# One weight product for both batches, its result copied by transfers, and all down weights split by ScalarE and VectorE

## The edit

Each weight block is multiplied once with a left side that holds both batches (16 products in place of 32): partitions 0 to 63 of the result are batch 0's high and low halves, 64 to 127 those of batch 1. VectorE writes it into the second half of G. Eight transfers, two for each four products, copy partitions 0 to 63 to both halves of batch 0's region, and one transfer more repeats batch 1's. GpSimd converts no down weights of the second MoE; ScalarE and VectorE do all eight, the first two ahead of G. The raw weights use other buffers and another order of loads. The places of the router's work change, and in the filling steps the first router's products stand ahead of the first units.

```diff
@@ -237,30 +237,28 @@
 
         W1B_FROM = 3
 
-        POOL_W2B = (6, 7, 5, 4)
-        W2B_FROM = 1
+        assert NB == 2 and 2 * NB * M == P
+        NG = 2 * NE
+        GROUP = 4
 
         def w1a_raw(e):
 
-            return (stage[:, 0, :], stage[:, 1, :], *(a[:, :].bitcast(f32) for a in halves))[e % 4]
+            return (*(a[:, :].bitcast(f32) for a in halves), stage[:, 0, :], stage[:, 1, :])[e % 4]
 
         def w2b_raw(e):
 
-            return spare[:, e % 2, :] if e in POOL_W2B else w2s[:, e % 2, :]
-
-        def w2b_turn(k):
-
-            e = k // 4 - W2B_FROM
-            return e if k % 4 == 3 and 0 <= e < NE - len(POOL_W2B) else None
-
-        ACT_EARLY = {11: (4,), 16: (8,), 17: (11,)}
-        DVE_EARLY = {2: (2, 3, 4), 14: (5, 6), 15: (7,), 16: (8, 9), 20: (10,), 21: (11, 12)}
-        PE_EARLY = {10: (0,), 13: (5,), 18: (8,)}
-
-        ACT_FILL = {NF + 1: (4,), NF + 5: (8, 11)}
-        DVE_FILL = {NF: (1,), NF + 1: (2,), NF + 2: (3,), NF + 3: (4,), NF + 4: (5, 6, 8, 9), NF + 5: (7,),
-                    NF + 7: (10, 11, 12)}
-        PE_FILL = {NF + 3: (5,), NF + 6: (8,)}
+            return (spare[:, 0, :], spare[:, 1, :], w2s[:, 0, :], w2s[:, 1, :])[e % 4]
+
+        W2B_AT = {3: (2,), 5: (3,), 7: (4,), 13: (5,), NG - 1: (6, 7)}
+
+        ACT_EARLY = {8: (4,), 11: (8,), 12: (11,)}
+        DVE_EARLY = {2: (2, 3, 4), 9: (5, 6), 10: (7,), 11: (8, 9), 13: (10,), 14: (11, 12)}
+        PE_EARLY = {7: (0,), 9: (5,), 12: (8,)}
+
+        ACT_FILL = {-2: {0: (4,), NF + 4: (8,), NF + 5: (11,)}, -1: {NF + 1: (4,), NF + 4: (8,), NF + 5: (11,)}}
+        DVE_FILL = {NF: (1,), NF + 1: (2, 3), NF + 2: (4, 5, 6), NF + 3: (7,), NF + 4: (8, 9), NF + 5: (10,),
+                    NF + 6: (11, 12)}
+        PE_FILL = {NF + 2: (5,), NF + 4: (8,)}
 
         def filling(tasks, places):
 
...
             def load_w1a(e):
-                if e < 2:
+                if 2 <= e < 4:
+                    sp.wait_ge(s["w_lo_ready"], e + 3)
+                if e >= 4:
+                    sp.wait_ge(s["g_product"], 2 * (e - 3))
+                sp.dma_start(w1a_raw(e), w1a[e, :, :]).then_inc(s[f"w1a_loaded{e}"], 16)
+
+            def load_w2b(e):
+                if 2 <= e < 4:
                     sp.wait_ge(s["w_lo_ready"], e + 5)
                 if e >= 4:
-                    sp.wait_ge(s["g_product"], 4 * (e - 3))
-                sp.dma_start(w1a_raw(e), w1a[e, :, :]).then_inc(s[f"w1a_loaded{e}"], 16)
-
-            def load_w2b(e):
-                if e < 2:
-                    sp.wait_ge(s["w_lo_ready"], e + 7)
-                elif e < 4:
-                    sp.wait_ge(s["w2b_lo_ready"], e - 1)
-                elif POOL_W2B.index(e) >= 2:
-                    sp.wait_ge(s["w2b_steps"], 3 * (POOL_W2B.index(e) - 1))
+                    sp.wait_ge(s["w2b_lo_ready"], e - 3)
                 sp.dma_start(w2b_raw(e).rearrange("p (f c) -> p f c", c=C),
                              w2b[e, :, :].rearrange("(f p) c -> p f c", p=P)).then_inc(s[f"w2b_loaded{e}"], 16)
 
-            load_w2b(6)
-            load_w2b(7)
-            load_w1a(2)
-            load_w1a(3)
+            def first_half(g):
+
+                return G[0:P // 2, NE * F + g * GROUP * 512:NE * F + (g + 1) * GROUP * 512]
+
+            def copy_group(g):
+                sp.wait_ge(s["g_ready"], NB + GROUP * (g + 1))
+                for rows in (slice(0, P // 2), slice(P // 2, P)):
+                    sp.dma_start(G[rows, g * GROUP * 512:(g + 1) * GROUP * 512], first_half(g)).then_inc(
+                        s["g_copied"], 16)
+
+            def repeat_second():
+                sp.wait_ge(s["g_copied"], 16 * 2 * (NG // GROUP))
+                sp.dma_start(G[0:P // 2, NE * F:GSZ], G[P // 2:P, NE * F:GSZ]).then_inc(s["g_repeated"], 16)
+
             sp.wait_ge(s["x_stored0"], 16)
             load(0)
             load_w1a(0)
             load_w1a(1)
+            load_w2b(0)
+            load_w2b(1)
+            load_w1a(2)
+            load_w1a(3)
             for slot in range(XT_N):
                 sp.wait_ge(s[f"x_stored{slot}"], 16 * len(range(slot, NQ, XT_N)))
-            load_w2b(0)
-            load_w2b(1)
+            load_w2b(2)
+            load_w2b(3)
             turn(0)
             sp.wait_ge(s["chunk_scores"], 1)
             load(1)
             load_w1a(4)
-            load_w2b(5)
             load_w2b(4)
             load_w1a(5)
-            load_w2b(2)
             load_w1a(6)
-            load_w2b(3)
+            load_w2b(5)
+            copy_group(0)
+            load_w1a(7)
+            load_w2b(6)
+            copy_group(1)
+            load_w2b(7)
             sp.wait_ge(s["chunk_scores"], 2)
             load(2)
-            load_w1a(7)
+            copy_group(2)
             turn(1)
+            copy_group(3)
+            repeat_second()
             sp.sem_inc(s["out_free"], 1)
             for c in range(-1, NCH):
                 sp_step(c)
...
-            def convert_down(e):
-                hi, lo, a = high_low(gp, "w2", W2B, e, w2b_raw(e))
-                k = 3 * POOL_W2B.index(e)
-                gp.wait_ge(s[f"w2b_loaded{e}"], 16)
-                nc.gpsimd.tensor_scalar(w2b_raw(e), w2b_raw(e), S_W, None, ALU.mult).then_inc(s["w2b_steps"], 1)
-                gp.wait_ge(s["w2b_steps"], k + 1)
-                nc.gpsimd.tensor_copy(hi, a).then_inc(s["w2b_steps"], 1)
-                gp.wait_ge(s["w2b_steps"], k + 2)
-                nc.gpsimd.tensor_tensor(lo, a, hi, ALU.subtract).then_inc(s["w2b_steps"], 1)
-
-            def gp_step(c, between=()):
...
-            convert_down(6)
-            convert_down(7)
-            gp_step(-3, (5,))
-            gp_step(-2, (4,))
-            all_steps(gp, lambda c: None if isinstance(c, int) and c == -2 else gp_step(c))
+            gp_step(-3)
+            all_steps(gp, gp_step)
 
 
...
@@ -779,14 +779,16 @@
 
             act.sem_inc(s["result_ready"], 1)
             one, two = act_step(-4, True), act_step(-3, True)
-            for k in range(NB + 4 * NE):
+            for slot in range(XT_N):
+                act.wait_ge(s[f"x_stored{slot}"], 16 * len(range(slot, NQ, XT_N)))
+            high_down(0)
+            high_down(1)
+            run(one, [11])
+            for k in range(NB + NG):
                 high_g(k)
-                if k == NB - 1:
-                    run(one, [11])
-                if k >= NB:
-                    run(two, ACT_EARLY.get(k - NB, ()))
-                    if w2b_turn(k - NB) is not None:
-                        high_down(w2b_turn(k - NB))
+                run(two, ACT_EARLY.get(k - NB, ()))
+                for e in W2B_AT.get(k - NB, ()):
+                    high_down(e)
             act.wait_ge(s["pads_cleared"], 1)
             load_flags(-3)
...
-                    e, b, q = (k - NB) // 4, (k - NB) % 4 // 2, (k - NB) % 2
-                    o = G[:, (b * NE + e) * F + q * 512:(b * NE + e) * F + (q + 1) * 512]
+                    o = G[:, NE * F + (k - NB) * 512:NE * F + (k - NB + 1) * 512]
                     hi, product = tmp16[:, k % 3, :], gbank(k)[:, :]
                 nc.vector.scalar_tensor_tensor(o, hi, negm[:, 0:1], product, ALU.mult, ALU.add).then_inc(
...
-            for k in range(NB + 4 * NE):
+            run(one, (8, 9))
+            low_down(0)
+            low_down(1)
+            for k in range(NB + NG):
                 low_g(k)
-                if k == 0:
-                    run(one, (8, 9))
-                if k >= NB:
-                    run(two, DVE_EARLY.get(k - NB, ()))
-                    if w2b_turn(k - NB) is not None:
-                        low_down(w2b_turn(k - NB))
-            v.wait_ge(s["g_ready"], NB + 4 * NE)
+                run(two, DVE_EARLY.get(k - NB, ()))
+                for e in W2B_AT.get(k - NB, ()):
+                    low_down(e)
+            v.wait_ge(s["g_ready"], NB + NG)
             load_flags(-3)
             all_steps(v, dve_step)
...
@@ -1335,11 +1336,11 @@
                    stop=True).then_inc(s["pe_setup_steps"], 1)
 
             def g_products(k):
-                e, b, q = (k - NB) // 4, (k - NB) % 4 // 2, (k - NB) % 2
+                e, q = (k - NB) // 2, (k - NB) % 2
                 pe.wait_ge(s[f"w1a_loaded{e}"], 16)
                 if k >= 4:
                     pe.wait_ge(s["g_ready"], k - 3)
-                mm(gbank(k)[:, :], HTr[:, b, :, :].rearrange("c r m -> c (r m)"),
+                mm(gbank(k)[:, :], HTr[:, :, :, :].rearrange("c b r m -> c (b r m)")[:, 2 * M:6 * M],
                    w1a_raw(e)[:, q * 512:q * 512 + 512], start=True, stop=True).then_inc(s["g_product"], 1)
 
...
@@ -1524,8 +1525,9 @@
                             us += plan(NF, layer1(pe.snap(re1, min_val=0, max_val=(NE - 1) * 2 * F), True))
                         if l1 and not l2:
                             late = filling(tasks, PE_FILL)
-                            late[15] = [lambda: pe.reg_add(npas, npas, n), lambda: load_flags(c)]
```

(32 more changed lines are left out.)

## The computation

```python
x (2, 11456, 128); inducing (32, 128); each MoE: w1 (8, 128, 1024), w2 (8, 1024, 128)

def mab(q, kv):
    s = scale * (q @ kv.transpose(0, 2, 1))
    s = s - s.max(-1, keepdims=True)
    a = np.exp(s)
    a /= a.sum(-1, keepdims=True) + 1e-09
    return a @ kv
h = mab(I, x)              # (2, 32, 128)
x = mab(x, h)              # then as (22912, 128)

# moe 1: logits from the normed x and expert_emb / tau; moe 2: x @ w_gate + modality_bias[modality_id]
expert_idx = np.argmax(logits, axis=1)
gate_w = softmax(logits)[np.arange(N), expert_idx]
for e in range(E):
    mask = expert_idx == e
    h = np.maximum(x[mask] @ w1[e], 0.0)
    out[mask] = gate_w[mask, None] * (h @ w2[e])
```

## Where the time went without the edit

| what | value |
|---|---|
| median of 3 runs | 1038.17 us (1036.72 to 1042.94) |
| the profiled execution | 1042.04 us, its span 1040.2 us, granted clock 0.973 |
| busy | PE 967.7, DVE 763.3, ACT 663.8, POOL 227.3 us |

### Its profile

How to read it: one execution, slowest core, us unless ns; L and a number is a source line. 1 busy time by engine, 2 the same in 40 slices (tenths; PEclk the granted TensorE clock), 3 DMA queues, 4 the chain that set the end, 5 groups by cost and what they waited for, 6 DMA issues and landing times.

```text
span 1040.2 us, 27223 instructions
## 1 busy us (share of the span) xinstructions
PE 967.7 (93%) x6367; PEld 500.5 (48%) x6367; DVE 763.3 (73%) x2217; ACT 663.8 (64%) x1618; POOL 227.3 (22%) x449
## 2 busy tenths in 40 slices
PE   7665886999999999999999999999999999999886
PEld 5453332555555555555555555555555555555443
DVE  5676875777878878778787787877878878778663
ACT  5453643667666766666666666667666766667553
POOL 6874421111121111111111211111121111111100
PEclk9898887999999999999999999999999999999999
DMA  9998600011011110110101101011011110110000
GB/s 342 386 398 290 187 19 22 26 31 43 25 45 29 28 46 25 42 33 25 50 25 40 35 25 49 25 31 44 25 45 29 28 46 25 42 33 25 19 23 22
DMA packets 66552, 70.99 MB, mean 68 GB/s; under 512 B 33326, under 2 KB 55638, under 8 KB 65225
## 3 DMA queue, kind: packets, MB, share of 16 engines
q1 hardware_dynamic: 66505, 70.41, 21.8%
HBM read 40.81 MB, written 23.55 MB: 62 GB/s over the span
## 4 chain that ended last, share of the span: by engine, by line
PE 86%; DMA 5%; DVE 3%; issue 3%; ACT 2%; POOL 1%; SPq 0%; ACTq 0%; DVEq 0%
PE y L1403 45%; PE up L1429 23%; PE up L1416 8%; DMA GW<-in_x 4%; PE y L1483 2%; PE up L1342 1%; PE TB L1445 1%; PE TB L1469 1%; PE SM L1457 1%; PE up L1262 1%; DVE hlo L968 1%; DMA spare<-in_moe_w 1%; PE y L1295 1%; PE y L1342 0%; PE TB L1251 0%
## 5 line engine op out<-in xcount | busy, mean ns | idle before, releaser
L968 DVE SCALAR_TENSOR_TENSOR hlo<-up,hhi 128x500 f16<-128x500 f32 x736 | 493.5, 671 | 177.5 <-ACT hhi L678 171.0
L678 ACT ACTIVATE hhi<-up 128x500 f16<-128x500 f32 x736 | 430.0, 586 | 216.7 <-PE up L1429 131.6
L1429 PE MATMUL up<-ytb,W1B 128*128 (+1 forms) x1104 | 274.2, 378 | 15.6 <-issue 13.4
L1403 PE MATMUL y<-hhi,W2A 128*128 128x500 f16 x736 | 217.0, 376 | 5.9 <-DVE hlo L968 5.9
L1403 PE MATMUL y<-hhi,GW 128*128 128x500 f16 x736 | 215.6, 374 | 0.7 <-DVE hlo L968 0.4
L1429 PEld LDWEIGHTS up<-ytb,W1B 128*128 x1104 | 108.1, 98 | 150.8 <-issue 40.9
L1416 PE MATMUL up<-E4T,GW 128*128 (+1 forms) x368 | 138.7, 380 | 3.0 <-DVE GW L943 2.2
L1403 PE MATMUL y<-hlo,W2A 128*128 128x500 f16 x368 | 138.2, 376 | 0.0
L1403 PE MATMUL y<-hlo,GW 128*128 128x500 f16 x368 | 137.5, 374 | 0.0
L1403 PEld LDWEIGHTS y<-hhi,W2A 128*128 x736 | 68.2, 97 | 73.4 <-issue 20.9
L1403 PEld LDWEIGHTS y<-hhi,GW 128*128 x736 | 66.6, 97 | 60.4 <-issue 8.2
(11 more groups left out here) (175 smaller groups left out, 1044.1 us busy)
## 6 DMA issues: line engine op xcount, KB each, us to landing
xth<-x_turned SPq DMA_DIRECT2D x46, 250.0 KB, 2.8
out<-yout SPq DMA_DIRECT2D x46, 250.0 KB
GW<-in_x SPq DMA_DIRECT2D x10, 1024.0 KB, 10.3
x_turned<-GW SPq DMA_DIRECT2D x10, 1000.0 KB, 9.5
wraw<-in_moe_w SPq DMA_DIRECT2D x16, 512.0 KB, 10.9
W1B<-in_moe_w SPq DMA_DIRECT2D x8, 512.0 KB, 11.3
spare<-in_moe_w SPq DMA_DIRECT2D x4, 512.0 KB, 6.4
x_turned<-GW SPq DMA_DIRECT2D x2, 750.0 KB, 7.2
```

Of the source, the lines that this page charges most:

```text
L678: nc.scalar.activation(hhi[:, (u % UP) * CT:(u % UP + 1) * CT], ups[u % UP][:, 0:CT], ACT.Relu).then_inc(s["hi_done"], 1)
L968: nc.vector.scalar_tensor_tensor(hlo[:, o:o + CT], ups[u % UP][:, 0:CT], 0.0, hhi[:, o:o + CT], ALU.max, ALU.subtract).then_inc(s["lo_done ...
L1403: ins = mm(y[:, 0:CT], W[:, bass.ds(woff + (fb * 2 * C + o), C)], h[:, k * CT:(k + 1) * CT], start=opens and fb == 0 and n == 0, stop=fb = ...
L1429: ins = mm(ups[k][:, 0:CT], W1B[:, bass.ds(woff + (wl * F + fb * P), P)], ytb[:, bass.ds(yoff + yl * CW, CT)], start=n == 0, stop=n == 2)
```

## On the chip

Change in run time: -0.51%.

The changed kernel takes 1034.89 us (median of 8 runs, 1031.46 to 1038.73) against 1039.7 us before (8 runs, 1036.72 to 1042.94). The ratio is 0.9949, with a 95% interval of 0.9932 to 0.9966: some 5 us faster, where 15 were forecast. The profiled execution took 1031.46 us, its span 1029.7 us.

What follows compares the result with a forecast made beforehand. VectorE was taken to pace the G stage, all on the path: 40.5 to about 27.5 us with the copy gains 13, the filling steps 2, the start nothing; 1038.2 - 15 = 1023 us, 1014 to 1030 in 8 cases of 10.

Steps and rivals of the forecast that it cites:

- The G stage: Set-up before the filling steps, first weight product to last G copy, paced by VectorE: from 40.5 to about 24.5 us.
- The copies of G: Ahead of the first filling step, copying G to the other partitions adds 2.9 us, by the 250 KB transfer.
- The start of the stage: Ahead of the G stage, HT's cast falls from 2.09 to some 0.3 us; down weights 0 and 1 offset it.
- The filling steps: Two steps between G stage and steady loop: the router ahead of the units shortens each by about 1 us.
- The strongest way to the other side: G copies queue behind loads and transpose, router waits for weights in both filling steps: 15 us lost and 2 more, 1040 us.

## Review

### Why the prediction of 1023 us was wrong

The kernel was predicted to gain 15 us (1014 to 1030 us, faster by over 1%) and gained some 5 (1034.89 us against 1039.7; ratio 0.9949 [0.9932, 0.9966]). The main cause is one term: the transfers that copy G to the other partitions. The first filling step starts 9.9 us after G is complete, 0.7 us before the change; so they add 9.2 us, where 2.9 us had been put. With the transfers and the wait left out the kernel took 1024.23 us, ratio 0.9856: the loop started 9.6 us earlier, and the ratios differ by 0.93%. The second miss is in the filling steps, 1.3 us lost where 2 had been forecast as gained.

- **The G stage (right).** Forecast: from 40.5 to about 24.5 us, as VectorE writes 16 blocks in place of 32, takes on more down weights and no longer waits for GpSimd. The trace shows 23.6 us, from the first weight product to the last write of G, with VectorE busy 21.3 of them; seven kernels with this stage took 23.6 to 25.4 us. Of the waits that fell away, GpSimd's was the small one: VectorE waited 1.0 us for it before the change, and 4.9 us for ScalarE's high halves, now 1.7.
- **The copies of G (the step that failed).** Forecast: "A copy of G to the other partitions then stands ahead of the first filling step: by the 250 KB transfer 2.9 us". The mechanism was right, its size was not. The 2.9 us were the median of eight loads of x, of which the five issued from 145 us on, where the DMA share was about 0.1, landed in 2.8 to 2.9 us and the three earlier ones in 3.2, 4.4 and 6.5. At the end of the G stage it is two transfers of 256 KB, issued behind a load of down weights, a load of x, the previous two copies and a transpose, in a stretch in which the DMA is over 90% busy. They landed 8.09 us after the last issue, and all eight copies took 9.0 us in the median; with 0.9 MB less of down weights to load they landed in 4.40 us, and the kernel took 1031.01 us, ratio 0.9924 [0.9901, 0.9946]. So the parts of the 6.3 us are seen: 3.7 us of contention with weight loads, 1.5 us by which the pair took more than one load of x even with the fewer loads, and about 1 us from G to the last issue. Even 2.9 us would not have been had from faster copies alone: the transpose of router weights, which the first products of the step need as well, landed 6.6 us after G was complete. To issue these copies ahead of the transpose changed nothing (ratio 0.9948): TensorE then waited for the transpose.
- **The start of the stage (right in its parts).** The cast of HT fell from 2.08 to 0.20 us once GpSimd converted no down weights, and down weights 0 and 1 were put there on VectorE; the first product came 1.1 us earlier, where no net gain was forecast. In the seven kernels with this set-up it came between 100.1 and 102.0 us, so the 1.1 us is near their spread.
- **The filling steps (wrong in the sum).** Forecast: each step about 1 us shorter, 2 us gained, and the gap ahead of the loop untouched. From the first filling step to the loop it took 35.2 us against 33.9. The router ahead of the units does gain: put back behind them, alone, this stretch took 36.7 us and the kernel 1036.82 us (ratio 0.9986); but that gain is in the first step alone (15.74 against 14.05 us), and neither step is shorter than before the change: 14.05 and 13.73 us, before 13.64 and 13.37. That is 0.8 us lost. The rest is in the gaps: TensorE's gap between the two steps grew from 0.83 to 3.3 us, while the gap ahead of the loop shrank from 6.1 to 4.15 us. The larger gap isn't the wait for transposed weights, since it stayed at 3.5 us with the router behind the units, nor the earlier read of the flags, since it was 3.67 us with that undone, nor the new places in the filling steps at all: it was 4.43 us with these steps as before.
- **The strongest way to the other side** named the right danger, that the copies queue behind loads and the transpose on the one transfer queue, and priced it at 15 us and more; it is 6.3 us over what was allowed for. Its other half, that each step's router waits for its transposed weights, lay hidden behind the copies in the first step: the transpose landed 9.0 us after its issue, 2.5 us ahead of the copies, and with the copies issued first it was what the step waited for (9.75 us). Without the copies it landed in 2.4 us and TensorE didn't wait for it. Ahead of the second step it cost nothing, as above.

In sum, by the profiles: 1.1 earlier start, 16.9 from the G stage, 9.2 lost to the copies, 1.3 lost in the filling steps, so the loop starts 7.5 us earlier. The timed gain of 5 us (3.5 to 7.1 by the interval) is less. From the loop's start to the end the eight profiled executions took 859.8 to 868.0 us, in no order that fits an edit, and no edit touches the loop; so a single pair of profiles (10.5 us apart) can't be set against the medians, and the last 2 to 3 us between 7.5 and 5 stay unexplained.

What stays open is the gap. All kernels with the new G stage have 3.1 to 4.4 us there, and none was run that has the old G stage with the new filling steps. TensorE is waiting for nothing that the profile shows; the kernel has a conditional branch at each step's start. The DMA queue that the profile calls "instruction" says a little more. In the 3.3 us gap between the steps after the change, and in the 6.1 us gap ahead of the loop before it, it moved:

```profile
q8 instruction: 1, 0.02, 2.0%
```

```profile
q8 instruction: 2, 0.03, 3.6%
```

In the 0.83 us gap between the steps before the change it moved nothing. In each of the other gaps of the changed kernels, between the steps and ahead of the loop (3.1 to 5.1 us), there was one such packet of q8. During the first filling step q8 moved two packets before the change and one in each changed kernel. So the gap is short in the one kernel in which both came ahead of it. Which engine q8 serves, and whether TensorE waits for it, the trace doesn't say. The Trainium skill, Runtime: NRT & Kernel Launch, section "Instruction fetch mechanics", says that a taken branch to a target outside the fetched pages has to wait for a fetch; a shorter G stage moves all later instructions, so that would fit these packets, but no run here isolates it.

### What to carry to other kernels

Work that is halved by computing once and copying is only gained if the last copy isn't waited for: price the last transfer from the stretch in which it will run, with what is queued there, and not by the median of the same size in a quiet one. Where a stage ends in such a wait, ask what else must be loaded before it ends and can be loaded earlier or later; here the loads of two down weights alone were 3.7 us. And when the last producer and the last issue coincide in the chain, look up the producer's own line before blaming the order of issue.

### What the runs showed of the hardware

- Two copies of 256 KB within SBUF, from partitions 0 to 63, landed 4.40 us after issue with 0.9 MB less of weight loads and 8.09 us with them; 1 MB from 64 partitions to the other 64, issued alone, landed in 7.5 us.
- A transpose of router weights landed 2.4 us after its issue in one kernel and 9.0 us after it where copies and weight loads were in flight.
- A VectorE cast of 128x64 took 2075 ns beside a GpSimd subtraction of 128x1024, with which it ended (99.10 and 99.04 us), and 195 ns without.
- While TensorE stood idle for the copies its granted clock was 0.54 of full speed in the mean (the stretch from 124.4 to 134.3 us), near the lower of its two levels, 1.2 of 2.4 GHz. In the first filling step after it, it was 0.72, against 0.77 before the change and 0.75 with the copies left out, and the step took 14.05 us against 13.64 and 13.79. So the idle stretch cost at most some 0.4 us beyond itself, as an estimate from these rows.
- TensorE's gap between two steps was 0.83 us in one kernel, with no packet on the instruction queues, and 3.1 to 4.4 us in seven others, each with one packet of queue q8.
